# An MLP's first product by seven products of quarters instead of eight

## The edit

`u @ w_ch1` is made on quarters. One round takes two batches: the four quarters of the tokens are B11, B21, B12, B22 (even or odd feature tiles, first or second batch, `x_quarter`), each three feature tiles by 448 tokens. The weights of two hidden tiles are four quarters too. Seven products of quarters (M1 to M7) and sums ahead of and behind them give what eight gave. In numbers:

- **Sums of tokens** T1 to T4 (`sum_blocks`, VectorE, 128x1344), and hi and lo of seven blocks (`block_to_hi` ScalarE, `block_to_lo` VectorE), once for each of 2 rounds. All four sums wait until all weight sums are stored and the 24 channel tiles are done, and the first rounding of one waits for all four.
- **Sums of weights** (`sum_quads`, POOL, four operations of 128x384 for each of 6 groups): loaded and stored again by SP, 768 KB each way for each group, between the squares and rows of the token mixer in pieces 0 to 5. POOL splits no MLP weights any more.
- **Weights in parts** of 192 KB (128x384), loaded anew in each round through seven slots, rounded by ScalarE (`round_part`) and subtracted by VectorE (`part_to_lo`) three parts ahead of use: 66 parts a round, 42 of the first product and 24 of the second.
- **TensorE**: a product is 9 matmuls of 448 columns (`product`), 42 for each round. The second product is two passes (`fall(s, p, c)`: three feature tiles, both batches, 18 matmuls) of 12 parts, after all of a round's rises, so that all hidden values of a round lie in SBUF (`h_hi`, `h_lo`).
- **Behind the products**: `copy_first` (ScalarE) and seven adds (`add_product`, VectorE, 128x448) for each group make the four quarters of the hidden values, then relu and split in SBUF (`relu_to_hi`, `relu_to_lo`).

```diff
-BLOCKS = ((0, BANK), (BANK, 2 * SEQ)) * 2
+C_PAIRS, K_PAIRS = C_TILES // 2, D_TILES // 2
+ROUNDS = BATCH // 2
+M_ORDER = (M1, M2, M6, M7, M4, M5, M3)
+BLOCK_OF = {M1: B11, M2: B21, M6: T2, M4: T4, M7: T3, M5: T1, M3: B22}
+SLOTS = [3, 0, 1, 2, 3, 0] + [(1, 2, 3, 0, 4, 5, 6)[q % N_SLOTS] for q in range(ROUNDS * PARTS - 6)]
...
+            def load_quads(g):
+                after(sp, quads_stored, 16 * g)
+                sp.dma_start(quads[:, :, :], w_ch1[g].rearrange("m k p n -> p (m k) n")).then_inc(quads_loaded, 16)
+            def store_quads(g):
+                sp.wait_ge(quad_steps, 4 * (g + 1))
+                sp.dma_start(quad_scratch[g].rearrange("q p n -> p q n"), quads[:, :, :]
+                             ).then_inc(quads_stored, 16)
...
-            for j in range(HALVES):
+            load_quads(0)
+            for j in range(HALVES - 1):
                 store_squares(j)
                 load_block_rows(j)
-                if j == 3:
-                    sp.wait_ge(channel_ready, 2 * D_TILES)
-                    for c in range(2):
-                        load_mlp(c)
+                if j < C_PAIRS:
+                    store_quads(j)
+                if j + 1 < C_PAIRS:
+                    load_quads(j + 1)
...
+            def sum_quads(g):
+                pool.wait_ge(quads_loaded, 16 * (g + 1))
+                a11, a12, a21, a22 = [quads[:, e, :] for e in range(4)]
+                pool.tensor_tensor(a22, a21, a22, ALU.add).then_inc(quad_steps, 1)
...
+            def sum_blocks(s, e):
+                steps = 4 * s
+                if s == 0:
+                    dve.wait_ge(u2_made, D_TILES * 2)
+                    dve.wait_ge(channel_ready, BATCH * D_TILES)
+                    dve.wait_ge(quads_stored, 16 * C_PAIRS)
...
+                if n == 16:
+                    block_to_lo(0, B11)
+                if n == 19:
+                    block_to_lo(0, B21)
+                if n == BATCH * D_TILES - 2:
+                    part_to_lo(0)
...
+                for k in range(K_PAIRS):
+                    units = slice(k * P, (k + 1) * P)
+                    mm = products(psum[:, bank, 0:SEQ], (part_hi[SLOTS[q]][:, units], part_lo[SLOTS[q]][:, units]),
+                                  (block_hi[e][:, k, :], block_lo[e][:, k, :]),
+                                  k == 0, k == K_PAIRS - 1)
+                mm.then_inc(part_read, 1)
...
-                    up(0, j - 5)
+                    for m in M_ORDER[2 * (j - 5):2 * (j - 4)]:
+                        product(0, 0, m)
...
+            product(0, 0, M3)
+            for s in range(ROUNDS):
+                for g in range(0 if s else 1, C_PAIRS):
+                    for m in M_ORDER:
+                        product(s, g, m)
+                for p in range(2):
+                    for c in range(C_TILES):
+                        fall(s, p, c)
```

More of the change, by code:

```diff
@@ L247, in mixer_kernel @@
[L247 to L253, removed]
+        quads = place("quads", [P, 4, HALF], F32, AT_WORK + 100352)
@@ L550, in _ @@
-            spill(2)
-            sp.wait_ge(u2_made, D_TILES * BATCH)
-            for c in range(5, 7):
-                load_mlp(c)
-            spill(3)
[L555 to L575, removed]
@@ new lines, in block_to_lo, with part_to_lo @@
+            def block_to_lo(s, e):
+                dve.wait_ge(block_hi_made, N_BLOCKS * s + e + 1)
+                whole = block_raw[e][:, :, :]
+                if s == 0 and e in (B11, B21, B22):
+                    whole = x_quarter(int(e != B11), int(e == B22))
+                dve.tensor_tensor(block_lo[e][:, :, :], whole, block_hi[e][:, :, :].bitcast(F32), ALU.subtract
+                                  ).then_inc(block_lo_made, 1)
+            def part_to_lo(q):
+                if q < ROUNDS * PARTS:
+                    slot = SLOTS[q]
+                    dve.wait_ge(part_hi_made, q + 1)
+                    dve.tensor_tensor(part_lo[slot][:, :], part_raw[slot][:, :], part_hi[slot][:, :].bitcast(F32),
+                                      ALU.subtract).then_inc(part_lo_made, 1)
@@ new lines, in _, with rise @@
+            block_to_lo(0, B22)
+            part_to_lo(6)
+            part_to_lo(7)
+            add_product(0, 0, M4)
+            part_to_lo(8)
+            add_product(0, 0, M5)
+            relu_to_lo(0, 0, M4)
+            add_token_half(7)
+            def rise(s, g, steps):
+                for m in steps:
+                    part_to_lo(part_of(s, g, m) + 3)
+                    if m not in (M1, M2):
+                        add_product(s, g, m)
+                    if m == M2 and g > 0:
+                        relu_to_lo(s, g - 1, M3)
+                    elif m == M4:
+                        relu_to_lo(s, g, M2)
+                    elif m == M5:
+                        relu_to_lo(s, g, M4)
+                    elif m == M3:
+                        relu_to_lo(s, g, M5)
@@ new lines, in _ @@
+            rise(0, 0, (M3,))
+            for s in range(ROUNDS):
+                for g in range(0 if s else 1, C_PAIRS):
+                    rise(s, g, M_ORDER)
+                part_to_lo(fall_part(s, 0, 0) + 3)
+                relu_to_lo(s, C_PAIRS - 1, M3)
+                for c in range(1, FALLS):
+                    part_to_lo(fall_part(s, 0, c) + 3)
+                    if c == C_TILES - 1:
+                        add_fallen(s, 0)
+                    if s == 0 and 4 <= c < 8:
+                        sum_blocks(1, (T1, T2, T3, T4)[c - 4])
+                    if s == 0 and C_TILES - 3 <= c < C_TILES - 3 + N_BLOCKS:
+                        block_to_lo(1, c - (C_TILES - 3))
+                add_fallen(s, 1)
```

484 lines of the change are left out of this document (330 added, 154 removed).

## The computation

```python
x = attention(q, k, v)                      # 12 heads of 64, tanh cap, softmax
theta = x @ w_theta
y = w_tok_r @ (x * cos(theta)) + w_tok_i @ (x * sin(theta))   # over tokens
u = x + y
x = u + maximum(u @ w_ch, 0)                # the channel product
...
h = maximum(x.T @ w_tok1, 0) @ w_tok2       # 448 -> 256 -> 448, over tokens
u = x + h.T
h2 = maximum(u @ w_ch1, 0) @ w_ch2          # 768 -> 1536 -> 768, the MLP
out = u + h2
```

## Baseline

| | |
|---|---|
| three runs, us | 869.48, 866.19, 868.93 (median 868.93) |
| the profiled execution, us | 867.15 (its span 865.4) |
| TensorE busy | 850.2 us, 98%, 5068 matmuls |
| TensorE weight loads | 724.4 us, 84% |
| VectorE, ScalarE, POOL busy | 462.6, 321.2, 128.7 us |
| granted TensorE clock, mean | 0.998 |
| DMA | 72.96 MB, mean 84 GB/s |

### One profiled run, no edit

The page is one execution under the profiler, slowest core; times in us unless marked ns, Lnnn a source line. Parts: engine busy times, 40 slices in busy tenths (PEclk is TensorE's granted clock), DMA queues, the critical chain, the costliest instruction groups (busy, mean ns, idle before and its releaser), DMA issues.

```text
span 865.4 us, 12415 instructions
## 1 busy us (share of the span) xinstructions
PE 850.2 (98%) x5068; PEld 724.4 (84%) x5068; DVE 462.6 (53%) x701; ACT 321.2 (37%) x407; POOL 128.7 (15%) x83
## 2 busy tenths in 40 slices
PE   8999999998999999999999999999999999999998
PEld 6545554597899999999999998888999988889998
DVE  5899999999778786755455543313200310004002
ACT  6999999755355544512112211112000110001000
POOL 0253655222000000030040042600000000000000
PEclk9999999999999999999999999999999999999999
DMA  6647774244312222134422365400400110002001
GB/s 162 169 126 183 175 194 121 73 112 108 85 46 57 63 65 94 45 94 121 137 65 73 88 205 182 137 1 1 146 1 1 54 56 1 1 1 73 1 1 55
DMA packets 76135, 72.96 MB, mean 84 GB/s; under 512 B 37264, under 2 KB 71472, under 8 KB 76080
## 3 DMA queue, kind: packets, MB, share of 16 engines
q1 hardware_dynamic: 75856, 71.95, 29.7%
q10 hardware_dynamic: 224, 0.23, 0.1%
HBM read 52.63 MB, written 19.53 MB: 83 GB/s over the span
## 4 chain that ended last, share of the span: by engine, by line
PE 82%; DVE 12%; issue 4%; ACT 1%; POOL 0%; DVEq 0%; POOLq 0%; ACTq 0%
PE psum L1162 24%; PE psum L1164 24%; PE psum L1163 24%; PE psum L1203 4%; PE psum L1174 3%; DVE tile_sums L838 2%; DVE tile_sums L845 1%; DVE kq_hi L823 1%; PE psum L1230 1%; DVE sum_rows L860 1%; DVE x_t L851 1%; PE psum L1177 1%; DVE kq_lo L825 1%; DVE cos_z L940 1%; PE psum L1236 1%
## 5 line engine op out<-in xcount | busy, mean ns | idle before, releaser
L1103 DVE SCALAR_TENSOR_TENSOR relu_lo<-psum,relu_hi 128x512 fp32r<-128x512 f32 (+1 forms) x48 | 30.0, 624 | 266.7 <-ACT relu_hi L774 266.7
L774 ACT ACTIVATE relu_hi<-psum 128x512 fp32r<-128x512 f32 (+1 forms) x48 | 26.2, 545 | 301.3 <-PE psum L1164 301.3
L1162 PE MATMUL psum<-relu_hi,mlp 128*128 128x512 f32 (+1 forms) x288 | 104.2, 362 | 0.7 <-DVE x_t L1091 0.7
L1164 PE MATMUL psum<-wide_hi,mlp 128*128 128x512 f32 (+1 forms) x288 | 104.2, 362 | 0.0
L1163 PE MATMUL psum<-wide_lo,mlp 128*128 128x512 f32 (+1 forms) x288 | 104.1, 362 | 0.0
L1162 PE MATMUL psum<-wide_hi,mlp 128*128 128x512 f32 (+1 forms) x288 | 104.1, 362 | 0.0
L1164 PE MATMUL psum<-relu_hi,mlp 128*128 128x512 f32 (+1 forms) x288 | 104.1, 362 | 0.0
L1163 PE MATMUL psum<-relu_lo,mlp 128*128 128x512 f32 (+1 forms) x288 | 104.1, 362 | 0.0
L1203 PE MATMUL psum<-ring,values 128*32 128x448 f32 x768 | 81.3, 542 | 0.0
L664 ACT ACTIVATE ring<-psum,score_scale 128x1344 f32<-128x1344 f32 (+1 forms) x48 | 75.3, 1569 | 9.9 <-PE psum L1177 7.0
L667 ACT ACTIVATE ring<-ring,cap_col 128x1344 f32<-128x1344 f32 (+1 forms) x48 | 77.2, 1608 | 1.6
(11 more groups left out here) (133 smaller groups left out, 1899.2 us busy)
## 6 DMA issues: line engine op xcount, KB each, us to landing
kq_raw<-kq_t SPq DMA_DIRECT2D x47, 224.0 KB, 3.8
mlp_raw<-moe_w_ch SPq DMA_DIRECT2D x24, 384.0 KB, 6.2
values<-v SPq DMA_DIRECT2D x48, 112.0 KB, 3.5
inverse_rows<-inverse_scratch SPq DMA_DIRECT2D x12, 448.0 KB, 6.1
rows_scratch<-turned SPq DMA_DIRECT2D x112, 48.0 KB, 1.7
x_rows<-rows_scratch SPq DMA_DIRECT2D x28, 192.0 KB, 2.4
block_scratch<-block_turned SPq DMA_DIRECT2D x32, 168.0 KB, 2.8
rows_raw<-block_scratch SPq DMA_DIRECT2D x8, 672.0 KB, 4.6
```

The costliest lines, as they stand in the source:

```text
L774: act.activation(relu_hi[ring_slot(k, c)][:, 0:n_tokens], psum[:, c % 2, 0:n_tokens], ACT.Relu).then_inc(relu_hi_made, 1)
L1103: dve.scalar_tensor_tensor(out=relu_lo[ring_slot(k, c)][:, 0:n_tokens], in0=psum[:, c % 2, 0:n_tokens], scalar=0.0, in1=relu_hi[ring_slot( ...
L1162: pe.matmul(out, left[0], right[0], start=start, stop=False)
L1164: return pe.matmul(out, left[1], right[0], start=False, stop=stop)
```

## On the chip

Change in run time: -1.6%.

The changed kernel took 854.47 us (median of four runs, 852.75 to 856.14) against 868.89 of the kernel before (four runs, 866.19 to 869.48): a ratio of 0.984, 95% interval 0.981 to 0.987. The forecast was 853.4 us with a range of 846 to 861. The profiled execution took 852.75 us, with a span of 850.9, against 867.15 and 865.4 before; 852.6 had been worked out for it.

The account below looks back on a forecast made before the run. The MLP was taken as bound by TensorE's number of matmuls and the time of each. Terms -21.6 - 0.7 + 2.7 + 3.8 + 1.0 + 0.2 = -14.6 us, from 868.0, gave 853.4 us, range 846 to 861.

Parts of the forecast that it names:

- Removed matmuls, -21.6: MLP's first product: 756 matmuls instead of 864, 108 fewer at 0.200 us, all on the path, -21.6 us.
- blocks of 512 and 384 cost the same as two of 448, so the new halves bring nothing by themselves: MLP blocks: 0.2267 and 0.1736 us a matmul have mean 0.200, as at 448 columns, so no gain from halves.
- First down product, -0.7: Start of the MLP: TensorE's wait for x_t at 527.66 us goes, as M3 now stands there, -0.7 us.
- Conversions ahead of rows_lo, +2.7: Pieces 3, 4, 5: new VectorE conversions delay rows_lo and TensorE by 1.4, 1.1 and 0.2 us, bounds 0 and 4.4.
- The third tile waiting for its add, +3.8: tokens_down, pieces 5, 6, 7: third tile waits for VectorE's first add, 1.2, 0.5 and 2.1 us, bounds 1.5 and 7.
- POOL, +1.0: Token mixer: POOL's weight sums hold up VectorE's chains ahead of rows_lo, 0.9 us a time; +1.0 us, bounds 0 and 6.
- What should cost nothing: MLP: VectorE's 10.3 us per group fits under TensorE's 12.6, and weight parts arrive within 10.8 us, so no stalls.
- That the conversions hide (845.9): Token mixer: VectorE's added conversions cost TensorE nothing after all, giving 845.9 us; chance 0.12.
- That SP's queue comes late: Token mixer: quad loads and stores delay rows_raw, TensorE waits; 5 to 8 us over the sum, 859 to 861; chance 0.14.
- The slot ring: MLP rises: weight parts turn around slower than 10.8 us, making the kernel slower than before, over 872.3 us; chance 0.04.
- Waits at 84 products: MLP: each of 84 products begins with waits, 0.1 us each, 8 us in all, giving 861; chance 0.08.
- the signs that I gave: TensorE waits after 380 us: 3 to 14 us in all; rows_lo 1.1 to 1.4, pieces 5 and 7 x_t 1 to 2.

Follow-up runs that it names:

- the eighth product: Changed kernel with the matmuls of every M3 issued twice, 108 more and no other work: 878.11 us, ratio 1.011 to the kernel before.
- the mended kernel: Changed kernel with three conversions one channel tile earlier, first adds of tokens_down earlier, POOL's sums of groups 1 and 5 held back: 846.47 us, ratio 0.975.
- the block kernel: Kernel before with four MLP blocks of 448 tokens, wide and relu tiles placed 64 bytes higher, rows 448 instead of 512: 867.97 us, ratio 1.0002.

## Afterwards

### Why the prediction was right, point by point

- **Removed matmuls, -21.6.** Right: the eighth product gives 21.58. The step that carried it, 0.200 us, held because the changed kernel places its tiles as the stage I took it from. As I hadn't looked at where the tiles lie, that was luck. The sentence "blocks of 512 and 384 cost the same as two of 448, so the new halves bring nothing by themselves" failed for the kernel before as it stands: there 448 columns take 0.2027 us. With the new tiles on multiples of 128 the term would have been 1728 x 0.2000 - 1620 x 0.2027 = 17.2 us. The 189.2 ns that follow from the formula of the Trainium skill for a matmul by itself (TensorE: Matmul & The Clock Gate, Back-to-back issue gap) would give 20.4 us; no run here came to it.
- **First down product, -0.7.** The wait was 0.7 us, but the place cost 0.9 over an even step, and all of it went.
- **Conversions ahead of rows_lo, +2.7.** Right in place and size: 1.5, 1.1 and 0.3 us with POOL taken out. Moving them takes these away.
- **The third tile waiting for its add, +3.8.** Right in place, too high: 2.4 us. Piece 5 had 0.57 of 1.2 us, piece 6 0.12 of 0.5, piece 7 1.72 of 2.1. At piece 5 I had VectorE's transpose end 1.58 us after `tokens_up` began, and it was 1.24 in the changed kernel: TensorE had itself just been held back by the first part's split, which I had priced one line above and not carried on. And I added up durations, where VectorE's next operation starts some 0.08 us before the last one's end; over six of them that is about the rest. The run with moved conversions shows the first of the two from the other side: without that stall piece 5 waits 0.99 us.
- **POOL, +1.0.** The mechanism was right, the size too small: 2.4 us. I counted half of one operation a time. Each meeting with a `rows_lo` or the chain ahead of it cost 0.8 us, and piece 0 met two. The Trainium skill (SBUF — State Buffer, SBUF: two separate sides) says that a VectorE operation with two SBUF inputs and a POOL operation that reads SBUF lock each other out for a whole instruction, whichever starts first. The trace agrees, with 1.72 grown to 2.55 us on one side and 1.01 to 2.06 on the other.
- **What should cost nothing.** Right: no wait in the rises or falls, VectorE at 74 to 75% in the rises where I had 80.
- **The two misses offset each other** (+1.4 for POOL, -1.4 for the third tiles), so that the total was closer than its parts; that is luck too. So is part of the agreement of the profiled execution (852.75 against 852.6): no clock fell in it, while the kernel before had 0.81 in the window of 12 to 21 us. Of the signs that I gave, the waits sum to 8.0 us, between the 3 and 14 that I allowed, but piece 3 waited 2.3 us where I had 1.1 to 1.4, and piece 5's third tile 0.4 where I had 1 to 2.
- **Rivals.** That the conversions hide (845.9) is refuted as the change stands, but what it named as possible is the mended kernel, 846.5. That SP's queue comes late: no wait for `rows_raw` on TensorE's path; not seen. The slot ring: refuted down to five slots. Waits at 84 products: none.
- **Left out of the forecast**: the clock that may fall behind a long gap. It is 1.5 us behind a gap of piece 0 or 3 in four of eight executions. How much of the spread of the times it explains isn't shown, since the clock also falls in the first stages, of either kernel.

**What stays open.** Of the placing, only moving tiles were shifted, and in the block kernel their row length changed too; what it is in the address that costs 0.0027 us a matmul, and whether weights show the same, was not tried. What decides whether the clock falls behind a wait isn't settled either: it does in some executions of one kernel and not in others, behind 2.3 us and behind 1.8.

### What to carry to other kernels

Price a saved matmul by the distance between starts, and take that from tiles that lie in memory as the new ones will. Then look for the engine that has room on average and none at one place: here a conversion of 1.5 us in the wrong slot of VectorE's queue, or an operation of POOL's beside it, cost TensorE nearly its full length, while in the MLP, from 534 to 846 us, VectorE works 161 us of 312 where it had worked 64 of 338, and that cost nothing. Compare the order of the instructions ahead of each wait before and after; moving a few of them by one place, and two waits on the engine with slack, gave 8.0 us more, over half of what the change itself had brought.

### What the runs showed of the hardware that I had not expected

- A float32r matmul of 448 columns goes at 0.2027 us where its moving tile starts on a multiple of 128 bytes and at 0.2000 where it starts 64 bytes off: 1.3%, 4 to 5 us in this kernel, seen both ways. Blocks of 512 and 384 columns on such multiples showed 0.2267 and 0.1736, a mean of 0.200, so no such loss shows in them; they were not shifted.
- A gap of 2.3 us of waiting, 2.7 from start to start, can be followed by some 3 us at the lower clock, which adds more than half of the gap's own length again. One wait of 1.8 us was followed by such a fall, while the wait at the same place (1.75 us) passed without one in the changed kernel's first execution.
- A two-input operation on VectorE and one on POOL that overlap delay each other: by 0.8 us for VectorE's, by 0.25 to 1.4 for POOL's.
